# w_in in four column groups, products in feature quarters folded by a 0/1 matrix

### What does this kernel compute?

```python
x = attention(q, k, v, mem_k, mem_v)          # (3072, 512)
logits = x @ phi                               # (3072, 32)
d = softmax(logits, axis=0)                    # over the tokens
slot_input = d.T @ x                           # (32, 512)
for e in range(8):
    slot_out[e] = np.maximum(slot_input[e] @ w1[e], 0) @ w2[e]
c = softmax(logits, axis=1)                    # over the slots
x = c @ slot_out                               # (3072, 512)
h = x @ w_in                                   # w_in: (512, 2048)
r = np.maximum(h, 0)
g = s * (r * r) + b
return g @ w_out                               # w_out: (2048, 512)
```

### Which lines change?

w_in is laid out and loaded as four groups of 512 columns with all features, each followed by one load of w_out. For each piece of columns (128, 384, 512, 512, 512) every feature quarter is multiplied by itself into its own 32 rows of a PSUM bank (`partial`); the four quarters are copied to SBUF and one float32 matmul by the 0/1 matrix `fold` adds them up and repeats the sum in all four row groups (`folded`). Rows 0 to 63 of wh then hold the high part and rows 64 to 127 the low part twice; comb's low rows move to match. The first two pieces are made ahead of the first block, the other three inside its steps 0, 1, 4, 5, 8 and 9. `idle` issues matmuls of ident by ident whose result nothing reads. Buffers are moved within the ring. The core of the diff:

```diff
@@ -209,6 +217,8 @@
         w2_at = [w2_first[:, i] if i < 3 else flat[:, (i - 3) * HSLOT:(i - 2) * HSLOT] for i in range(EXP)]
         w_in_at = flat[:, 5 * HSLOT:7 * HSLOT]
         W_OUT = 0
+        PIECES = [(0, P), (P, 512 - P)] + [(g * 512, 512) for g in range(1, NG)]
+        PART_B, WH_B = (0, 2, 6, 6, 6), (1, 3, 7, 7, 7)
 
         SB, TB, OB = (0, 1), (2, 3), (4, 5)
         RB, LB = 6, 7
...
@@ -261,13 +271,11 @@
                 sp.wait_ge(eout_made, (2, 2, 3, 3)[i])
                 sp.dma_start(ring[:, W_OUT, i * 2048:(i + 1) * 2048], w_out[i]).then_inc(wo_loaded[i], 16)
 
-            load_out(0)
-            for f in range(FK):
-                if f == 2:
-                    sp.wait_ge(hid_made, EXP // 2)
-                sp.dma_start(w_in_at[:, f * F2:(f + 1) * F2], w_in[f * P:(f + 1) * P]).then_inc(wi_loaded[f], 16)
-            for i in range(1, 4):
-                load_out(i)
+            for g in range(NG):
+                if g % 2 == 0:
+                    sp.wait_ge(hid_made, 3 + g // 2)
+                sp.dma_start(w_in_at[:, g * 2048:(g + 1) * 2048], w_in[g]).then_inc(wi_loaded[g], 16)
+                load_out(g)
 
             with sp.Fori(0, NB) as n:
                 for t in range(TT):
...
@@ -292,11 +300,13 @@
                 nc.gpsimd.affine_select(out=view, in_=view, compare_op=ALU.not_equal, fill=1.0, base=-32 * nf,
                                         pattern=[[-64, 2], [-1, PER]], channel_multiplier=1
                                         ).then_inc(ident_ready, 1)
-            for g in range(GROUPS):
+            for g in range(REP):
                 pool.wait_ge(ident_ready, 4 + NF + g)
                 nc.gpsimd.affine_select(out=sel[:], in_=sel[:], compare_op=ALU.not_equal, fill=1.0, base=-32 * g,
                                         pattern=[[-1, SLOTS]], channel_multiplier=1).then_inc(ident_ready, 1)
-            pool.wait_ge(ident_ready, 4 + NF + GROUPS)
+            pool.wait_ge(ident_ready, 4 + NF + REP)
+            nc.gpsimd.tensor_copy(fold[:].rearrange("p (r s) -> p r s", r=REP),
+                                  sel[:].unsqueeze(1).to_broadcast([P, REP, SLOTS])).then_inc(fold_ready, 1)
             nc.gpsimd.memset(slotT[:], 0.0).then_inc(slotT_cleared, 1)
 
         @block.scalar
...
@@ -393,13 +403,19 @@
 
             raw = ring[:, W_OUT].rearrange("p (f c) -> p f c", f=KF)
 
-            def wh_high(g):
-
-                if g == 0:
-                    act.wait_ge(wh_made, 1)
-                for i in range(2):
-                    nc.scalar.activation(wh[2 * i * SLOTS:(2 * i + 1) * SLOTS, g * 512:(g + 1) * 512],
-                                         bank[6][g * SLOTS:(g + 1) * SLOTS, :], ACT.Copy).then_inc(wh_hi, 1)
+            def part_copy(k):
+
+                first, count = PIECES[k]
+                act.wait_ge(part_made, k + 1)
+                nc.scalar.activation(part[:, first % 512:first % 512 + count], bank[PART_B[k]][:, 0:count], ACT.Copy
+                                     ).then_inc(part_ready, 1)
+
+            def wh_high(k):
+
+                first, count = PIECES[k]
+                act.wait_ge(wh_made, k + 1)
+                nc.scalar.activation(wh[:, first:first + count], bank[WH_B[k]][:, 0:count], ACT.Copy
+                                     ).then_inc(wh_hi, 1)
 
             def square(n, f):
 
...
@@ -414,15 +430,22 @@
                 act.wait_ge(wo_loaded[f // 4], 16)
                 nc.scalar.activation(wo_hi[:, f], raw[:, f], ACT.Copy).then_inc(wo_hi_ready, 1)
 
-            act.wait_ge(eout_made, 2)
-            for f in range(4):
-                wo_high(f)
+            wo_high(0)
+            wo_high(1)
+            for k in range(2):
+                part_copy(k)
+            for k in range(2):
+                wh_high(k)
             for f in range(KF):
-                if f < 4:
-                    wh_high(f)
-                else:
+                if f >= 4:
                     wo_high(f)
                 square(f, f)
+                if f < 2:
+                    wo_high(f + 2)
+                if f % 4 == 0 and f // 4 + 1 < NG:
+                    part_copy(f // 4 + 2)
+                if f % 4 == 1 and f // 4 + 1 < NG:
+                    wh_high(f // 4 + 2)
             with act.Fori(1, NB) as n:
                 for f in range(KF):
                     square(n * KF + f, f)
...
@@ -516,9 +539,11 @@
 
                 dve.wait_ge(comb_hi, 2 * b + h + 1)
                 at_col = b * S + h * HALF * P
-                cols = comb[2 * SLOTS:P, at_col:at_col + HALF * P]
-                nc.vector.tensor_tensor(cols, bank[RB][2 * SLOTS:P, 0:HALF * P], cols.bitcast(F32), ALU.subtract
-                                        ).then_inc(comb_lo, 1)
+                for i in (1, 3):
+                    rows = slice(i * SLOTS, (i + 1) * SLOTS)
+                    cols = comb[rows, at_col:at_col + HALF * P]
+                    low_part = nc.vector.tensor_tensor(cols, bank[RB][rows, 0:HALF * P], cols.bitcast(F32), ALU.subtract)
+                low_part.then_inc(comb_lo, 1)
 
 
             nc.vector.memset(neg_max[:], -LOWEST).then_inc(stats_set, 1)
...
@@ -621,15 +646,13 @@
                                       bank[7][:, 0:FK * 2 * PER].rearrange("p (f s) -> p f s", f=FK)
                                       ).then_inc(eoutT_ready, 1)
 
-            def wh_low(g):
-
-                cols = slice(g * 512, (g + 1) * 512)
-                dve.wait_ge(wh_hi, 2 * g + 2)
-                nc.vector.tensor_tensor(wh[SLOTS:2 * SLOTS, cols], bank[6][g * SLOTS:(g + 1) * SLOTS, :],
-                                        wh[0:SLOTS, cols].bitcast(F32), ALU.subtract).then_inc(wh_lo, 1)
-                dve.wait_ge(wh_lo, 2 * g + 1)
-                nc.vector.tensor_copy(wh[3 * SLOTS:P, cols], wh[SLOTS:2 * SLOTS, cols].bitcast(F32)
-                                      ).then_inc(wh_lo, 1)
+            def wh_low(k):
+
+                first, count = PIECES[k]
+                cols = wh[2 * SLOTS:P, first:first + count]
+                dve.wait_ge(wh_hi, k + 1)
+                nc.vector.tensor_tensor(cols, bank[WH_B[k]][2 * SLOTS:P, 0:count], cols.bitcast(F32), ALU.subtract
+                                        ).then_inc(wh_lo, 1)
 
 
             dve.wait_ge(const_loaded, 32)
...
@@ -670,17 +693,19 @@
                     dve.wait_ge(colsum_ready, f - 1)
                 nc.vector.tensor_tensor(colsum[:], first, raw[:, f], ALU.add).then_inc(colsum_ready, 1)
 
-            for f in range(4):
-                wo_low(f)
-                if f > 0:
-                    column_sum(f)
+            wo_low(0)
+            wo_low(1)
+            wh_low(0)
+            wh_low(1)
             for f in range(KF):
-                if f < 4:
-                    wh_low(f)
-                else:
+                if f >= 4:
                     wo_low(f)
                 low(f, f)
-                if f >= 4:
+                if f < 2:
+                    wo_low(f + 2)
+                if f % 4 == 1 and f // 4 + 1 < NG:
+                    wh_low(f // 4 + 2)
+                if f > 0:
                     column_sum(f)
 
             dve.wait_ge(bias_made, 1)
...
@@ -937,15 +962,33 @@
             down_transposes(EXP // 2 - 1)
 
 
-            slot = w_in_at.rearrange("p (f c) -> p f c", f=FK)
+            w_in_g = w_in_at.rearrange("p (g f c) -> p g f c", g=NG, f=FK)
+
+            def partial(k):
+
+                first, count = PIECES[k]
+                g = first // 512
+                pe.wait_ge(wi_loaded[g], 16)
+                for f in range(FK):
+                    last = nc.tensor.matmul(bank[PART_B[k]][f * SLOTS:(f + 1) * SLOTS, 0:count], eoutT[:, f],
+                                            w_in_g[:, g, f, first % 512:first % 512 + count], start=True, stop=True)
+                last.then_inc(part_made, 1)
+
+            def folded(k):
+
+                first, count = PIECES[k]
+                pe.wait_ge(part_ready, k + 1)
+                nc.tensor.matmul(bank[WH_B[k]][:, 0:count], fold[:], part[:, first % 512:first % 512 + count],
+                                 start=True, stop=True).then_inc(wh_made, 1)
+
+            idle(3, 3)
+            pe.wait_ge(fold_ready, 1)
             pe.wait_ge(eoutT_ready, EXP // 2)
-            for f in range(FK):
-                pe.wait_ge(wi_loaded[f], 16)
-                for g in range(4):
-                    last = nc.tensor.matmul(bank[6][g * SLOTS:(g + 1) * SLOTS, :], eoutT[:, f],
-                                            slot[:, f, g * 512:(g + 1) * 512],
-                                            start=(f == 0), stop=(f == FK - 1))
-            last.then_inc(wh_made, 1)
+            partial(0)
+            partial(1)
+            idle(7, 1)
+            folded(0)
+            folded(1)
 
             def hidden(n, blk, f):
 
...
@@ -971,8 +1014,12 @@
                     if not (last and f + 2 >= KF):
```

(34 more changed lines are left out.)

### What did one profiled run look like?

How to read it: one execution, slowest core, us unless ns; L and a number is a source line. 1 busy time by engine, 2 the same in 40 slices (tenths; PEclk the granted TensorE clock), 3 DMA queues, 4 the chain that set the end, 5 groups by cost and what they waited for, 6 DMA issues and landing times.

```text
span 476.4 us, 12214 instructions
## 1 busy us (share of the span) xinstructions
PE 432.9 (91%) x5151; PEld 324.0 (68%) x5151; DVE 261.7 (55%) x502; ACT 199.6 (42%) x365; POOL 2.8 (1%) x14
## 2 busy tenths in 40 slices
PE   2687788878999859999799999999999999999996
PEld 2555565656633327888588888888888888888885
DVE  2367777867521058886644464446444644464443
ACT  2256464646221137555334444444444444444441
POOL 2000000000000000000000000000000000000000
PEclk9899999999999887999999999999999999999999
DMA  7889999999889990000200020002000200020002
GB/s 290 310 335 418 419 417 418 419 420 429 354 329 422 422 410 6 2 1 1 89 0 1 0 89 0 0 0 88 0 0 0 88 0 0 0 87 2 0 1 88
DMA packets 13508, 75.71 MB, mean 159 GB/s; under 512 B 2224, under 2 KB 2224, under 8 KB 9392
## 3 DMA queue, kind: packets, MB, share of 16 engines
q1 hardware_dynamic: 13488, 75.44, 39.1%
HBM read 69.14 MB, written 6.29 MB: 158 GB/s over the span
## 4 chain that ended last, share of the span: by engine, by line
PE 79%; DMA 12%; DVE 4%; issue 3%; ACT 2%; SPq 0%; DVEq 0%; ACTq 0%
PE bank L961 19%; PE bank L962 19%; PE bank L963 19%; DMA v_win<-in_v 7%; PE bank L952 5%; DMA ring<-in_w_in 4%; PE bank L886 3%; PE bank L726 3%; PE bank L709 2%; PE bank L740 2%; PE bank L718 2%; PE bank L910 2%; PE bank L834 1%; DMA qkT<-in_qk 1%; PE bank L771 1%
## 5 line engine op out<-in xcount | busy, mean ns | idle before, releaser
L961 PE MATMUL bank<-wo_hi,g_hi 128*128 128x512 f32 x384 | 152.4, 397 | 3.3 <-DVE y_out L664 2.5
L962 PE MATMUL bank<-wo_lo,g_hi 128*128 128x512 f32 x384 | 151.8, 395 | 0.0
L963 PE MATMUL bank<-wo_hi,g_lo 128*128 128x512 f32 x384 | 150.7, 393 | 0.0
L648 DVE TENSOR_TENSOR sqr<-relu 128x512 f32<-128x512 f32 x96 | 66.4, 692 | 107.6 <-ACT relu L408 107.3
L408 ACT ACTIVATE relu<-bank 128x512 f32<-128x512 f32 x96 | 57.4, 598 | 159.2 <-PE bank L952 155.4
L961 PEld LDWEIGHTS bank<-wo_hi,g_hi 128*128 128x128 f32 x384 | 72.6, 189 | 21.5 <-DVE y_out L664 3.2
L963 PEld LDWEIGHTS bank<-wo_hi,g_lo 128*128 128x128 f32 x384 | 72.7, 189 | 16.7
L962 PEld LDWEIGHTS bank<-wo_lo,g_hi 128*128 128x128 f32 x384 | 72.7, 189 | 16.2
L652 DVE TENSOR_TENSOR g_lo<-sqr,g_hi 128x512 fp32r<-128x512 f32 x96 | 66.6, 693 | 4.1
L411 ACT ACTIVATE g_hi<-relu 128x512 fp32r<-128x512 f32 x96 | 61.0, 635 | 3.1
L952 PE MATMUL bank<-comb,wh 128*128 (+1 forms) x96 | 39.3, 412 | 2.7 <-DVE wh L631 2.5
(11 more groups left out here) (110 smaller groups left out, 300.3 us busy)
## 6 DMA issues: line engine op xcount, KB each, us to landing
ring<-in_w SPq DMA_DIRECT2D x16, 1024.0 KB, 10.9
qkT<-in_qk SPq DMA_DIRECT2D x16, 876.0 KB, 8.6
v_win<-in_v SPq DMA_DIRECT2D x16, 780.0 KB, 10.7
ring<-in_w SPq DMA_DIRECT2D x5, 2048.0 KB, 13.5
w_first<-in_w SPq DMA_DIRECT2D x3, 2048.0 KB, 13.3
out<-y_out SPq DMA_DIRECT2D x24, 256.0 KB, 2.1
ring<-in_w_out SPq DMA_DIRECT2D x4, 1024.0 KB, 19.9
ring<-in_w_in SPq DMA_DIRECT2D x4, 1024.0 KB, 14.8
```

What stands on the lines that cost most here:

```text
L648: nc.vector.tensor_tensor(sqr[:, f % 2], relu[:, f % 2], relu[:, f % 2], ALU.mult).then_inc(sqr_ready, 1)
L961: nc.tensor.matmul(bank[t][:], g_hi[:, f % 4, cols], wo_hi[:, f], start=(f == 0), stop=False)
L962: nc.tensor.matmul(bank[t][:], g_hi[:, f % 4, cols], wo_lo[:, f], start=False, stop=False)
L963: last = nc.tensor.matmul(bank[t][:], g_lo[:, f % 4, cols], wo_hi[:, f], start=False, stop=(f == KF - 1))
```

### How long did it take before?

| | |
|---|---|
| time, median of 3 runs | 477.13 us (476.46 to 479.96) |
| profiled execution | 478.18 us, its span 476.4 us |
| mean granted TensorE clock | 0.981 of full speed |
| TensorE busy | 432.9 us (91%) |
| VectorE busy | 261.7 us (55%) |
| ScalarE busy | 199.6 us (42%) |
| HBM read | 69.14 MB |

### Faster or slower?

The edit cost 0.69% of the run time.

The changed kernel took 481.13 us (median of 13 runs, 479.3 to 487.5) against 478.19 us before (13 runs, 476.5 to 480.6): a ratio of 1.0069, 95% interval 1.0046 to 1.0093. It is slower: the ratio, which is taken from the fast runs alone, gives 3.3 us, and the medians differ by 2.9 us. Its profiled execution took 481.95 us, with a span of 480.1 us.

The account below looks back on a forecast made before the run. TensorE was taken as the bound from 184.99 us on, with a wait for the w_in load ahead of it. Terms: -5.4 (wait) - 2.6 (clock) + 2.4 (late groups) = -5.6 us, giving 471.5 us, range 469.3 to 474.8.

Parts of the forecast that it names:

- 2.4 had been allowed: First block, on TensorE: three late groups at 0.93 us each, 2.8 us, less one group of quarters hidden in a wait.
- A group's four quarters cost about 0.5 us of TensorE, its fold about 0.43: First block: quarters run side by side, about 0.5 us; a fold about 0.43 like L983; three groups 2.8 us.
- let the quarters of the first group hide in a wait: TensorE: of the three groups' 2.8 us, one group of quarters hides in a wait, 2.4 us left.
- VectorE and ScalarE have room within the 3 us steps: First block: both engines were to have room for the late groups' work within the 3 us steps; no cost given.
- the strongest way to a slower kernel: Late groups stall every fourth step, about 2 us each, clock still falling: 479 us; slower by over 1%: 0.05.
- The first output matmul comes 5.6 us after eoutT: Ahead of the output: w_in wait removed, chain starts at 168.5, first output matmul near 174.1, gain 5.4 us.
- The other two legs: Ahead of the output: extra copy and fold about 1.0 us, then the old chain, shortened, about 4 us.
- If the clock stays up at the start of the output, 2.6 us: First twelve output matmuls: fillers close idle gaps; 5.4 us at clock 0.50 becomes about 2.8, gaining 2.6 us.

### Why was the prediction wrong?

The forecast was 471.5 us, 5.6 us faster than the 477.13 us given then; measured was about 3 us slower (481.13 against 478.19 us; 3.7 us between the two profiled executions). **The main cause is the work for the last three column groups of w_in inside the first block: it costs about 8.5 us there, where 2.4 had been allowed.** Each group needs the products of four feature quarters ("quarters"), a matmul that adds them up ("fold"), and a copy and a subtraction behind it. With the three groups left out the first block took 51.5 us and the kernel 471.8 us; with them the block took 60.1 us and the kernel 481.1.

1. *A group's four quarters cost about 0.5 us of TensorE, its fold about 0.43: failed, by a factor of two.* Those prices were read from rows of the kernel before, as if one record were one matmul: eight records of its product with w_in took 1.11 us, and one record of its bias matmul 0.43 us. But each float32 matmul leaves two records in this trace. The timeline of the kernel before shows 24 and 8 records for a product that is 16 matmuls in the program, and two for the bias matmul, which is one:

```profile
168.58 2.95 PE L945 MATMUL bank<-ring,eoutT 128*32 128x512 f32 x24 [0.28 <-DVE eoutT L620]
173.03 1.06 PE L945 MATMUL bank<-ring,eoutT 128*32 128x512 f32 x8 [1.50 <-DMA ring<-in_w_in]
...
229.74 1.02 PE L983 MATMUL bank<-colsum,b_mat 128*128 128x512 f32 x2
```

A group's quarters took 0.99 us and its fold 0.87 us, so three groups need 5.6 us of TensorE, 4.6 of them behind the first output matmul. Putting back these matmuls alone cost 4.9 us. The fold took 0.87 us where a float32r matmul of the same size took 0.23, a factor of 3.8. On "FP8 and Floating Point Precision", section "TensorE Precision Notes", the Trainium skill says that true float32 takes four passes through the array. The trace agrees in time. The forecast also let the quarters of the first group hide in a wait. They did so only in part: the first output matmul started 0.74 us after g_lo, the last thing it waits for, and 0.10 us after it with the groups left out. These 0.6 us and the 8.5 in the block make up the 9.3 us between the two kernels, nearly. (Its own sum, 2.8 less 0.5, is 2.3 and not 2.4.)

2. *"VectorE and ScalarE have room within the 3 us steps": failed.* Average room was there, but not at the right moment. TensorE issues a fold behind the output matmuls of the step before. ScalarE reaches its copy of the folded sum earlier, waits up to 1.7 us at it, and the next squares queue behind, as do VectorE's squares behind its subtraction. From the start of the fold to the end of the g_lo that the next step needs it takes 4.9 us (195.25 to 200.13), longer than one step, so TensorE sat idle once per group, 3.0 us in all. Those stalls cost 3.7 us (60.07 less the 56.39 with the matmuls alone); the 0.7 us beyond the idle time lie in the first output matmul behind each stall, 0.47 us in the chain of waits in place of 0.23. The prediction had named such stalls as the strongest way to a slower kernel, with about 2 us per group; it was about 1.2. (Three times 2 us on its other terms gives 480 us, not its 479.) With two groups issued one step earlier, two of three waits vanished and the block took 2.9 us less, with the same work.

3. *The first output matmul comes 5.6 us after eoutT (slot_out transposed, the other operand), a gain of 5.4 us: only 2.3 came.* The wait for w_in did go. But from eoutT to the last of the first quarters it took 3.1 us instead of 0.6. In the run that put back the matmuls alone, with the same program up to there, the clock was at 1.00 and not at 0.50, and this leg took 1.5 us; so about 1.5 us are the clock's, and about 0.9 us the price of fillers and quarters, which are float32 too. (Up to the first output matmul that run took 7.24 us instead of 8.78.) The other two legs, 1.5 us for copy and fold and 4.2 us after it, were near the forecast (1.0 and 4); 0.6 of the 4.2 are the quarters of point 1.

4. *If the clock stays up at the start of the output, 2.6 us: held there.* The output started at 1.00, and the first block without the late groups took 2.4 us less than before (51.53 against 53.97). But the slow stretch was not gone: it fell between eoutT and the output instead, where it cost the 1.5 us of point 3. That the fillers kept the clock up for the output is not settled: without them the kernel took 479.5 us, inside the spread.

Put together, from the profiled executions: -2.26 (from eoutT to the first output matmul) - 2.44 (clock) + 4.86 (matmuls) + 3.68 (stalls) = +3.84 us, and -0.14 from the stages ahead of eoutT and behind the first block give the 3.7 by which the two spans differ. That the added work is the cause was shown by taking it out and by putting back one part; that ScalarE's order of work makes the stalls rests on the trace and on the earlier issue, and moving ScalarE's copy itself was not tried.

### What carries over to other kernels?

Before work is moved from a stage that waits for a load into a stage that TensorE bounds, price it by whole matmuls, with the number of records per matmul in the trace: here float32 cost almost four times a float32r matmul of the same size, and the moved work (8.5 us in the block) cost more than the wait it removed and the clock it gave back (4.7 us). A chain across TensorE, ScalarE and VectorE that takes longer than a step (here 4.9 us against 3.0) has to be issued more than a step ahead of its use: in this trace ScalarE and VectorE worked through their instructions in the order of the program, so independent squares waited behind the copy and the subtraction. The busy shares (ScalarE 42%, VectorE 55% before) said nothing about that.

### What was not expected of the hardware?

The granted clock fell to 0.50 to 0.58 between 168 and 171 us in three runs with the fillers (the changed kernel, the one without late groups, the one with earlier issue), though TensorE was busy all through that window. The windows of the latter two (the clock is the third figure from the right):

```profile
168.00:171.00 3.00, 3.00 (x26) 2.30 (x27) 1.67 (x10) 0.28 (x1) 0.00 (x0) 0.58 1.00 415
...
168.00:171.00 3.00, 3.00 (x23) 1.51 (x22) 1.04 (x2) 0.72 (x2) 0.00 (x0) 0.54 1.03 429
```

In the run with the matmuls alone, which has the same program up to there, it stood at 1.00. In all four TensorE had been idle for 1.7 to 2.0 us between 157 and 163 us. In the run with the matmuls alone the clock was at 0.50 from 159 to 162 us, and in the one without late groups it was at 0.50 from 162 to 165 us as well as in the window above. So the place of the slow stretch differs between executions of nearly the same program, what decides it is open, and it is worth about 1.5 us between eoutT and the first output matmul.
